# A squared gate moved from VectorE to ScalarE in a kernel with a recurrence and two MLPs

**Profile.** The page is one execution under the profiler, slowest core; times in us unless marked ns, Lnnn a source line. Parts: engine busy times, 40 slices in busy tenths (PEclk is TensorE's granted clock), DMA queues, the critical chain, the costliest instruction groups (busy, mean ns, idle before and its releaser), DMA issues. The chain is left out here.

```text
span 1165.1 us, 22061 instructions
## 1 busy us (share of the span) xinstructions
PE 1078.1 (93%) x9424; PEld 856.2 (73%) x9424; DVE 808.0 (69%) x1512; ACT 384.7 (33%) x882; POOL 133.0 (11%) x114
## 2 busy tenths in 40 slices
PE   5069989999999999999989998999999999999998
PEld 5057767677777777777767776788888888888886
DVE  7989799977887889688965559764454544445443
ACT  3033434333333333333332344343332323233322
POOL 1522332210001000100000004320000000000000
PEclk7555989999998999999989999999999999999999
DMA  6015455544453444444434337610000000000000
GB/s 258 0 50 208 156 177 193 198 167 146 162 180 142 153 166 180 149 163 142 166 116 160 134 136 261 237 45 1 28 1 1 28 1 28 1 28 1 28 1 27
DMA packets 32225, 128.49 MB, mean 110 GB/s; under 512 B 4352, under 2 KB 4480, under 8 KB 32128
## 3 DMA queue, kind: packets, MB, share of 16 engines
q1 hardware_dynamic: 32128, 127.09, 30.6%
HBM read 109.77 MB, written 17.30 MB: 109 GB/s over the span
## 5 line engine op out<-in xcount | busy, mean ns | idle before, releaser
L1050 DVE SCALAR_TENSOR_TENSOR gf<-ua,ub 128x512 f32<-128x512 f32 x96 | 66.5, 692 | 196.2 <-ACT ub L1008 196.2
L379 PE MATMUL ybank<-ghi,wpair 128*128 128x512 f32 x240 | 107.6, 448 | 4.9 <-DVE ghi L745 4.9
L365 PE MATMUL hbank<-xhi,wpair 128*128 128x512 f32 x240 | 106.4, 443 | 0.9 <-DVE xlo L731 0.9
L367 PE MATMUL hbank<-xhi,wpair 128*128 128x512 f32 x240 | 98.0, 408 | 0.0
L366 PE MATMUL hbank<-xlo,wpair 128*128 128x512 f32 x240 | 97.2, 405 | 0.0
L530 ACT ACTIVATE ua<-hbank 128x512 f32<-128x512 f32 x80 | 47.2, 591 | 150.5 <-PE hbank L367 150.5
L380 PE MATMUL ybank<-ghi,wpair 128*128 128x512 f32 x240 | 94.8, 395 | 0.0
L1055 DVE TENSOR_TENSOR glo<-gf,ghi 128x512 fp32r<-128x512 f32 x112 | 86.7, 774 | 3.9
L974 PE MATMUL ybank<-ghi,w2hi 128*128 128x512 f32 x216 | 84.1, 389 | 0.0
L975 PE MATMUL ybank<-ghi,w2lo 128*128 128x512 f32 x216 | 84.1, 389 | 0.0
L385 PE MATMUL ybank<-glo,wpair 128*128 128x512 f32 x240 | 81.1, 396 | 0.2
(11 more groups left out here) (182 smaller groups left out, 2462.0 us busy)
## 6 DMA issues: line engine op xcount, KB each, us to landing
wpair<-wsplit SPq DMA_DIRECT2D x80, 768.0 KB, 4.3
kc<-chain_in SPq DMA_DIRECT2D x48, 448.0 KB, 5.2
wraw<-w_mlp SPq DMA_DIRECT2D x32, 384.0 KB, 4.6
wsplit<-wpair SPq DMA_DIRECT2D x16, 768.0 KB, 4.1
kblk<-k_block SPq DMA_DIRECT2D x6, 768.0 KB, 7.2
out_t<-x SPq DMA_DIRECT2D x6, 768.0 KB, 3.3
kg<-gram_in SPq DMA_DIRECT2D x16, 256.0 KB, 5.0
x<-gram_in SPq DMA_DIRECT2D x2, 768.0 KB, 6.0
```

Source lines behind the costliest of these rows:

```text
L365: e.matmul(hbank[F % 2][:, :], wh[:, c], xhi[x][:, k, :], start=k == 0, stop=False)
L367: m = e.matmul(hbank[F % 2][:, :], wl[:, c], xhi[x][:, k, :], start=False, stop=k == KC - 1)
L379: e.matmul(ybank[k][:, :], wh[:, c], ghi[F % 2][:, :], start=f == 0, stop=False)
L1050: e.scalar_tensor_tensor(gi[:, :], ua[i][:, :], 6.0, ub[i][:, :], ALU.min, ALU.mult)\
```

**Starting point.**

- median of 3 runs: 1164.2 us (1163.23 to 1166.68)
- profiled execution: time, span: 1166.9 us, 1165.1 us
- TensorE matmul (PE) busy: 1078.1 us, 93%
- VectorE (DVE) busy: 808.0 us, 69%
- ScalarE (ACT) busy: 384.7 us, 33%
- 390 to 490 us: PE, DVE, ACT busy: 96.29, 85.80, 33.26 us
- 800 to 1165 us: PE, DVE, ACT busy: 359.84, 165.88, 109.54 us

**Reference program.**

```python
for t in range(S):                        # a recurrence for each of B * H = 32 heads, S = 768, D = 48
    y[:, :, t] = einsum('bhd,bhde->bhe', q[:, :, t], state)
    v_old = einsum('bhde,bhd->bhe', state, k_n[:, :, t])
    state = state + bt * einsum('bhd,bhe->bhde', k_n[:, :, t], v[:, :, t] - v_old)
x = y as (3072 tokens, 384)

h = x @ w_in                              # first MLP, 384 -> 2048 -> 384
g = where(h >= 1, h, where(h <= -1, 0, (h + 1) ** 2 / 4))
x = g @ w_out

h = x @ w_in2                             # second MLP
g = h * clip(h + 3, 0, 6) / 6
out = g @ w_out2
```

**Modification.** The gate becomes max(h, clip((h + 1) / 2, 0, 1)^2). ScalarE makes the clipped value with two relus, squares it and later rounds the gate; VectorE takes the maximum with h, read from PSUM, and the remainder. Each ScalarE operation that reads the one before waits for it on a semaphore. The rounding and the remainder move to other places in the queues of ScalarE and VectorE, and the pieces of the inverse are dealt out anew. The second MLP's gate is as before.

```diff
 # ScalarE, beside the recurrence
+            def then(ins):
+                ins.then_inc(act_own, 1)
+                own[0] += 1
+                e.wait_ge(act_own, own[0])
...
             def gate(F):
                 e.wait_ge(h_mm, F + 1)
-                e.activation(ua[F % 2][:, :], hbank[F % 2][:, :], ACT.Relu, scale=0.5, bias=0.5)
-                e.activation(ub[F % 2][:, :], hbank[F % 2][:, :], ACT.Relu, scale=0.5, bias=-0.5).then_inc(u12_sb, 1)
+                u = ua[F % 2][:, :]
+                then(e.activation(u, hbank[F % 2][:, :], ACT.Relu, scale=-0.5, bias=0.5))
+                then(e.activation(u, u, ACT.Relu, scale=-1.0, bias=1.0))
+                e.activation(u, u, ACT.Square).then_inc(u_in, 1)
+
+            def gate_hi(F):
+                e.wait_ge(gf_sb, F + 1)
+                e.activation(ghi[F % 2][:, :], gf[F % 2][:, :], ACT.Copy).then_inc(ghi_sb, 1)
...
+                    if s:
+                        gate_hi(F0 + 2 * s - 1)
                     if s == FIRST_INV and ahead:
                         norm(g + 1)
                     gate(F0 + 2 * s)
...
                     if F0 + 2 * s + 2 < NF:
                         split_w(2 * s + 2)
+                    gate_hi(F0 + 2 * s)
                     if s:
                         transposed(t - 1)
                     update_out(t, R)
...
+                gate_hi(F0 + NF - 1)
                 transposed(SL * g + SL - 1)
 # VectorE, beside the recurrence
             def gate(F, fill):
                 i = F % 2
-                e.wait_ge(u12_sb, F + 1)
-                signal(e.scalar_tensor_tensor(gp[:, :], ua[i][:, :], 1.0, ua[i][:, :], ALU.min, ALU.mult))
-                at = own[0]
+                e.wait_ge(u_in, F + 1)
                 fill()
-                e.wait_ge(dve_own, at)
-                signal(e.tensor_tensor(gf[i][:, :], gp[:, :], ub[i][:, :], ALU.add))
-                at = own[0]
+                e.tensor_tensor(gf[i][:, :], ua[i][:, :], hbank[i][:, :], ALU.max).then_inc(gf_sb, 1)
                 fill()
-                e.wait_ge(dve_own, at)
-                e.tensor_copy(ghi[i][:, :], gf[i][:, :]).then_inc(ghi_sb, 1)
-                fill()
+
+            def gate_lo(F):
+                i = F % 2
                 e.wait_ge(ghi_sb, F + 1)
                 e.tensor_tensor(glo[i][:, :], gf[i][:, :], ghi[i][:, :].bitcast(fp32), ALU.subtract)\
                     .then_inc(glo_sb, 1)
-                fill()
...
-                given = (0, 0, 0, 1, 2, 0, 0, 0, 1, 0, 0, 0, 1)
-                inv = filler(g + 1, shares(9 * (SL - FIRST_INV) - 5, given)) if ahead else nothing
+                given = (0, 1, 1, 1, 0, 0, 0, 1, 1)
+                inv = filler(g + 1, shares(8 * (SL - FIRST_INV) - 1, given)) if ahead else nothing
...
+                    if s:
+                        gate_lo(F0 + 2 * s - 1)
                     if s == FIRST_INV and ahead:
                         norm(g + 1)
+                    fill()
                     gate(F0 + 2 * s, fill)
                     if s:
                         transposed(t - 1)
+                    fill()
+                    gate_lo(F0 + 2 * s)
+                    fill()
                     if last:
-                        gate(F0 + 2 * s + 1, nothing)
+                        gate(F0 + 2 * s + 1, fill)
                         state(t, R)
...
+                gate_lo(F0 + NF - 1)
                 transposed(SL * g + SL - 1)
                 if ahead:
                     invert_out(g + 1)
 # second block, first MLP's last tile: the same three activations; VectorE takes the maximum, rounds and subtracts
...
-                    e.scalar_tensor_tensor(gp[:, :], ua[i][:, :], 1.0, ua[i][:, :], ALU.min, ALU.mult)\
-                        .then_inc(gp_own, 1)
-                    e.wait_ge(gp_own, f + 1)
-                    e.tensor_tensor(gi[:, :], gp[:, :], ub[i][:, :], ALU.add).then_inc(gf_own, 1)
+                    e.tensor_tensor(gi[:, :], ua[i][:, :], hbanks[i][:, :], ALU.max).then_inc(gf_sb, 1)
```

More of the change, by code:

```diff
@@ L62, in gated_delta_then_two_mlps @@
         ua = [sb(f"ua{i}", [128, TT]) for i in range(2)]
-        ub = [sb(f"ub{i}", [128, TT]) for i in range(2)]
-        gp = sb("gp", [128, TT])
         gf = [sb(f"gf{i}", [128, TT]) for i in range(2)]
@@ L136, in gated_delta_then_two_mlps @@
         whi_sb, wlo_sb = sem("whi_sb"), sem("wlo_sb")
-        h_mm, u12_sb, ghi_sb, glo_sb, pr_mm, acc_sb = (
-            sem(x) for x in ("h_mm", "u12_sb", "ghi_sb", "glo_sb", "pr_mm", "acc_sb"))
+        h_mm, u_in, gf_sb, ghi_sb, glo_sb, pr_mm, acc_sb = (
+            sem(x) for x in ("h_mm", "u_in", "gf_sb", "ghi_sb", "glo_sb", "pr_mm", "acc_sb"))
         xs_hi, xs_lo, out_st = sem("xs_hi"), sem("xs_lo"), sem("out_st")
         dve_own, inv_own, pool_own = sem("dve_own"), sem("inv_own"), sem("pool_own")
-        gp_own, gf_own = sem("gp_own"), sem("gf_own")
+        act_own = sem("act_own")
         def pairs(ap, width, lo=0, w=D):
@@ L473, in _ @@
         def _(e):
+            own = [0]
+            def then(ins):
+                ins.then_inc(act_own, 1)
+                own[0] += 1
+                e.wait_ge(act_own, own[0])
             def gram_out(n, src):
@@ L914, in gated_delta_then_two_mlps @@
         ua += [sb(f"ua{i}", [128, TT]) for i in range(2, 4)]
-        ub += [sb(f"ub{i}", [128, TT]) for i in range(2, 4)]
+        ub = [sb(f"ub{i}", [128, TT]) for i in range(4)]
         ghi += [sb(f"ghi{i}", [128, TT], fp32r) for i in range(2, 4)]
@@ L1003, in gate @@
                 if m < NG:
-                    e.activation(ua[i][:, :], hb[:, :], ACT.Relu, scale=0.5, bias=0.5)
-                    e.activation(ub[i][:, :], hb[:, :], ACT.Relu, scale=0.5, bias=-0.5).then_inc(u12_sb, 1)
+                    for n, (hx, sc) in enumerate(((hb, -0.5), (ua[i], -1.0))):
+                        e.activation(ua[i][:, :], hx[:, :], ACT.Relu, scale=sc, bias=-sc).then_inc(act_own, 1)
+                        e.wait_ge(act_own, 2 * (NF * m + f) + n + 1)
+                    e.activation(ua[i][:, :], ua[i][:, :], ACT.Square).then_inc(u_in, 1)
                 else:
                     e.activation(ua[i][:, :], hb[:, :], ACT.Relu, bias=3.0)
-                    e.activation(ub[i][:, :], hb[:, :], ACT.Copy, scale=1.0 / 6.0).then_inc(u12_sb, 1)
+                    e.activation(ub[i][:, :], hb[:, :], ACT.Copy, scale=1.0 / 6.0).then_inc(u_in, 1)
             def read_out(m):
@@ L1042, in gate @@
                 gi = gf[i % 2]
-                e.wait_ge(u12_sb, F + 1)
+                e.wait_ge(u_in, F + 1)
                 if m < NG:
-                    e.scalar_tensor_tensor(gp[:, :], ua[i][:, :], 1.0, ua[i][:, :], ALU.min, ALU.mult)\
-                        .then_inc(gp_own, 1)
-                    e.wait_ge(gp_own, f + 1)
-                    e.tensor_tensor(gi[:, :], gp[:, :], ub[i][:, :], ALU.add).then_inc(gf_own, 1)
+                    e.tensor_tensor(gi[:, :], ua[i][:, :], hbanks[i][:, :], ALU.max).then_inc(gf_sb, 1)
                 else:
                     e.scalar_tensor_tensor(gi[:, :], ua[i][:, :], 6.0, ub[i][:, :], ALU.min, ALU.mult)\
-                        .then_inc(gf_own, 1)
-                e.wait_ge(gf_own, F - NF * MT0 + 1)
+                        .then_inc(gf_sb, 1)
+                e.wait_ge(gf_sb, F + 1)
                 e.tensor_copy(ghi[i][:, :], gi[:, :]).then_inc(ghi_sb, 1)
```

**After the run.** Run time went up by 1.9%.

The changed kernel takes 1187.1 us (median of 6 runs, 1183.6 to 1194.0); the kernel before, run beside it, took 1164.6 us. The ratio is 1.0189, with a 95% interval of 1.0167 to 1.0211: slower by about 22 us.

The account below looks back on a forecast made before the run. TensorE was taken to set the time beside the recurrence, with VectorE mostly in its shadow. Terms: 14 us (Fs) + 4 (group ends) - 3 (waits back) = +15 us, so 1179 us, between 1167 and 1190; slower 0.81.

Parts of the forecast that it names:

- The wait on Fs: Beside the recurrence, TensorE waits about 0.45 us for the copy Fs in about 31 of 40 steps: 14 us lost.
- Gains of about 3 us on TensorE's waits for MT: Beside the recurrence, relieved VectorE gives back about 3 us of TensorE's 3.3 us on ghi and 3.3 us on MT.
- Group ends: At 4 group ends, the inverse's transposes stand behind a last remainder that waits for ScalarE: 1 us added each.
- The second block: The MLP's last 16 units, projected two units after their gate, should hide the longer chain; no loss in the sum.

**Why the change made the kernel slower, and the prediction: right in kind, with terms mis-sized.**

**The main cause.** Beside the recurrence ScalarE works in program order, and the gate stands ahead of the small copy Fs. TensorE needs Fs 1.95 us after it has started the matmuls whose result Fs copies. Before the change the gate was two overlapping activations and Fs was ready 0.34 us early. The change puts three activations there, each waiting for the one before: Fs starts 1.83 us after the gate instead of 0.98 us, and TensorE starts 0.57 us late on it. An undisturbed step grows from 13.01 to 13.59 us, and TensorE waits for Fs in 31 steps. Two kernels with all of the change's work, which differ only in the place of Fs, behind the gate or between its first and second activation, took 1184.5 and 1168.7 us (in both, long pieces of VectorE's inverse were spread over more places); that 15.7 us of the 22 us lost hang on this place is shown. The kernel before with nothing but three chained activations put in lost 18.5 us. In the changed kernel as it stands, moving Fs alone gave 1180.2 us, 7 us less: a later wait of TensorE, for the remainder glo, then grew from 1.1 to 1.9 us, and in two of four places the granted clock fell behind it.

**The forecast of a slower kernel, 1179 us between 1167 and 1190, held; measured were 1187 us, so 22 us were lost where 15 were forecast.** The mechanism was the one forecast, but the sum came out this near partly by luck: all of its terms were too favourable, and a gain that was not forecast took 3.5 us back. In the profiled executions, 1165.1 and 1186.1 us, the steps of the four later groups that carry the MLP lost 12.9 us together, the four group ends 7.5 us and the rest, from the last step on, 4.2 us, while the first such group gained 3.5 us. Of the terms of the sum:

- *The wait on Fs, forecast as 0.45 us in 31 steps, 14 us.* The chain itself was sized well: 1.78 us from the gate's start to Fs's were forecast, 1.83 measured (0.63, 0.66 and 0.54). What was mis-sized is the price of the wait. The profile calls the wait 0.49 us, counted from the shown end of the matmuls ahead, but the step grows by 0.58 us: 31 steps of that would be 18 us (an estimate), and the two kernels above give 15.7 us. The length of the step between two starts of the same line is the better measure than the wait's own number.
- *Gains of about 3 us on TensorE's waits for MT, a masked product that VectorE makes for the recurrence, and for the rounded gate ghi.* None came in sum: 6.6 us of waits on MT and ghi became 8.6 us on glo and ghi. The wait on MT did go: the fourth step of three groups, in which it stood, took 14.8 us before and 13.6 us after. But the third step of the same groups went from 13.0 to 15.0 us. There the next inverse begins, and the remainder glo stands behind three of VectorE's transposes of 2 us, which makes TensorE wait 1.1 us in each of four groups. Spreading these brought the waits on glo from 4.9 to 1.8 us, this step to 13.6 us and the time from 1187.1 to 1184.5 us, which the intervals alone would not prove.
- *Group ends, forecast as +1 us each, because the inverse's transposes stand behind a last remainder that waits for ScalarE.* From the start of a group's last step to that of the next group's first it took 18.9 to 19.1 us before and 20.8 to 20.9 us after: 1.8 to 2.0 us each, of which 0.58 us is the wait on Fs in the last step. So about 1.3 us against the 1 us forecast. The reason was only in part the forecast one: in the kernel before with three chained activations put in, and VectorE's work and order untouched, the group ends already took 20.2 to 20.6 us. VectorE waited there for the gate of the group's last unit, at one of these ends 1.4 us in the kernel before and 1.9 us with the chain put in.
- *The second block, forecast as free.* It lost 3.5 us (472.7 to 476.2 us). Its matmuls do hide the longer gate, and waits of 0.53 and 0.60 us on ghi and glo went. But ScalarE also splits the second MLP's weights there, behind the gate, and the loads of weights stand in one queue behind waits for those splits. The first wait of TensorE for such a load grew from 1.52 to 3.61 us, and from 722 to 726 us, behind it, the granted clock was 0.66; behind the shorter wait before the change it had been 1.00. With that block's old gate put back it took 473.4 us, with a first wait of 1.52 us and a clock of 1.00. The prediction looked at the gate's own consumer and not at what else waits behind it on the same engine.
- *A gain that was not forecast.* From its first step's start to its eighth's the first group that carries the MLP took 100.4 us instead of 103.9 us, although five waits on Fs lie there. VectorE had been busy for 92.5 of the 103.9 us, more than in later groups, and fell to 72.1 of 100.4. The clock explains little of it: from 150 to 190 us it was 0.91 before and 1.00 after, but in the group's first step 1.00 before and 0.89 after, and over the whole stretch 0.97 and 0.98. How much belongs to either was not tried.

**Where the moved work went.** VectorE's 102.6 us less bought little: some of it in the first group, and the wait on MT, which the later wait on glo took back. Elsewhere VectorE was off the path: from 390 to 490 us it had been busy for 85.8 of 100 us and TensorE for 96.3. ScalarE, with 33% of its time busy, looked free, but its idle time is not where the gate is: the gate sits in a stretch of 2 us with 0.34 us to spare. The Trainium skill's page Perfetto Trace Analysis, section Optimizing Scalar/DVE Operations, says that moving work to ScalarE may make sense when VectorE is saturated. The trace does not contradict it: where VectorE was nearly full, 92.5 of 103.9 us in the first group, the time fell by 3.5 us, and elsewhere most steps became longer.

**What stays open.** With Fs early and the pieces spread, 1168.7 us, the kernel is still at 1.0020 (1.0000 to 1.0041) of the one before, so it is about as fast and not faster. Its profiled execution, 1164.3 us against 1165.1, shows losses and gains that cancel: 5.5 us lost at the group ends, 4.0 us in the first steps of the later groups and 3.1 us from the last step on, against 8.2 us gained in the first group and 5.2 us in the steps that had waited for MT. The granted clock in those first steps was 0.69 to 0.88, and 0.78 to 0.87 before the change; what share of the 4.0 us it has, and what each of the others would give by itself, was not tried.

**What to carry to other kernels.**

Before work is moved to an engine that is idle two thirds of the time, look up in the timeline what stands behind the new work in that engine's program order and how early it is ready today; here 0.34 us of slack against 0.85 us of delay decided over 15.7 us. If an operation must wait for the one before it, try the urgent small operation of another stage between them: here it was done 0.82 us before it was needed and made the chain longer by 0.42 us, which cost TensorE nothing once VectorE's long pieces no longer stood ahead of the remainder (its waits on ghi and glo were 3.7 and 1.8 us with and without it). And when one wait is removed and the time hardly falls, look whether the next wait grew and whether the clock fell behind it, before the theory is dropped.

**What the runs showed of the hardware.**

- Chaining costs ScalarE its overlap. Two independent activations of 128x512 start 0.50 us apart though each is shown with 0.60 us; with a wait for the first's end they start 0.63 to 0.66 us apart. The same section of the Trainium skill's page Perfetto Trace Analysis says that the fixed overhead of an instruction is about twice as long in the profile as it is in engine time, since the acknowledgement of the write overlaps with the next instruction. The traces agree as far as the overlap of 0.10 us without a wait goes; that it is the acknowledgement no run shows.
- In the changed kernel with the copy Fs moved ahead and nothing else, a wait of TensorE of only 1.92 us, which ended at 404.56 us, went with a granted clock of 0.82 from 402 to 408 us and 0.61 from 408 to 414 us, and that step took 18.44 us instead of 15.4 us. This happened in two of four groups of the profiled execution, and the six times of this kernel lie between 1173.9 and 1184.5 us. In the changed kernel the wait at this place is 1.11 us, and the clock there stayed at 1.00.
- The four ends of groups that carry the MLP show the same in the kernel before: TensorE waited 2.2 to 3.5 us there for the new inverse (XH), and over the next group's first step the granted clock was 0.78 to 0.87.
